# The last batch's noise arithmetic in a two-level mixture kernel, with its temporaries in PSUM

## The diff under test

In the last batch, `noisy` writes t2, t3 and u into the second quarter of bank psQ[0], and a second copy of u, for ScalarE's logarithm alone, into psQ[1]; t0, t1, du, ln and the final sum stay in SBUF. The sum `t1 + 1` is therefore done twice in that batch. In all batches the comparison with 0 and the product behind it go to t2 instead of du. The first two batches keep all temporaries in SBUF.

```diff
--- before.py
+++ after.py
@@ -769,8 +769,7 @@
         home = small("rt_home", [P, E2])
         filling = small("rt_filling", [P, TT])
         lg = small("rt_lg", [P, 2 * HT, 2 * E2])
-        t = [small(f"rt_t{i}", [P, 2 * HT, E2]) for i in range(4)]
-        u, du, ln = (small(f"rt_{n}", [P, 2 * HT, E2]) for n in ("u", "du", "ln"))
+        wide = [small(f"rt_{n}", [P, 2 * HT, E2]) for n in ("t0", "t1", "t2", "t3", "u", "du", "ln")]
         top = small("rt_top", [P, 2 * HT, 8])
         idx = small("rt_idx", [P, 2 * HT, 8], U32)
         idf = small("rt_idf", [P, 2 * HT, 8])
@@ -835,6 +834,13 @@
         ps_t = ctx.enter_context(nc.psum_tensor("sl_psT", [P, 2, 512], F32))
         ps_y = ctx.enter_context(nc.psum_tensor("sl_psY", [P, 512], F32))
         ps_x = ctx.enter_context(nc.psum_tensor("sl_psX", [P, 512], F32))
+        free = psQ[0][:, HALF // 2:HALF].rearrange("p (i t e) -> p i t e", i=8, e=E2)
+        last_u = psQ[1][:, HALF // 2:HALF // 2 + 2 * HT * E2].rearrange("p (t e) -> p t e", e=E2)
+        last_batch = [wide[0], wide[1], *(free[:, i] for i in range(1, 4)), wide[5], wide[6]]
+
+        def temporaries(b):
+            return wide if b < 2 else last_batch
+
         turn_banks = [psX] * (3 * KC) + [psX, *psY]
 
         gates_loaded, gates_step, h_ready, h_hi, h_lo, y_ready, y_used = map(sem, (
@@ -1389,11 +1395,12 @@
                 act.activation(lgT[:], psQ[g % 2][0:4 * E2, 0:HALF], ACT.Copy).then_inc(taken, 1)
 
             def softplus(b):
-                t0, n = BATCHES[b]
+                n = BATCHES[b][1]
+                t0, t1, t2, t3, u, du, ln = temporaries(b)
                 act.wait_ge(magnitude_ready, b + 1)
-                act.activation(t[1][:, 0:n, :], t[0][:, 0:n, :], ACT.Exp, scale=-1.0).then_inc(exp_ready, 1)
+                act.activation(t1[:, 0:n, :], t0[:, 0:n, :], ACT.Exp, scale=-1.0).then_inc(exp_ready, 1)
                 act.wait_ge(u_ready, b + 1)
-                act.activation(ln[:, 0:n, :], u[:, 0:n, :], ACT.Ln).then_inc(ln_ready, 1)
+                act.activation(ln[:, 0:n, :], (u if b < 2 else last_u)[:, 0:n, :], ACT.Ln).then_inc(ln_ready, 1)
 
             def take_ratio(b):
                 t0, n = BATCHES[b]
@@ -1571,35 +1578,40 @@
 
             def noisy(b):
 
-                t0, n = BATCHES[b]
+                at, n = BATCHES[b]
+                t0, t1, t2, t3, u, du, ln = temporaries(b)
                 w, z = slice(0, n), lg[:, 0:n, E2:2 * E2]
-                link(dve.tensor_scalar(t[2][:, w], z, -1.0, None, ALU.mult))
-                dve.tensor_tensor(t[0][:, w], z, t[2][:, w], ALU.max).then_inc(magnitude_ready, 1)
+                link(dve.tensor_scalar(t2[:, w], z, -1.0, None, ALU.mult))
+                dve.tensor_tensor(t0[:, w], z, t2[:, w], ALU.max).then_inc(magnitude_ready, 1)
                 dve.wait_ge(exp_ready, b + 1)
-                dve.tensor_scalar(u[:, w], t[1][:, w], 1.0, None, ALU.add).then_inc(u_ready, 1)
-                dve.wait_ge(u_ready, b + 1)
+                if b < 2:
+                    dve.tensor_scalar(u[:, w], t1[:, w], 1.0, None, ALU.add).then_inc(u_ready, 1)
+                    dve.wait_ge(u_ready, b + 1)
+                else:
+                    dve.tensor_scalar(last_u[:, w], t1[:, w], 1.0, None, ALU.add).then_inc(u_ready, 1)
+                    link(dve.tensor_scalar(u[:, w], t1[:, w], 1.0, None, ALU.add))
                 link(dve.tensor_scalar(du[:, w], u[:, w], 1.0, None, ALU.subtract))
-                link(dve.tensor_scalar(t[2][:, w], du[:, w], 1e-30, None, ALU.max))
-                link(dve.reciprocal(t[3][:, w], t[2][:, w]))
-                link(dve.tensor_tensor(t[3][:, w], t[3][:, w], t[1][:, w], ALU.mult))
-                link(dve.tensor_scalar(du[:, w], du[:, w], 0.0, None, ALU.is_equal))
-                link(dve.tensor_tensor(du[:, w], du[:, w], t[1][:, w], ALU.mult))
-                link(dve.scalar_tensor_tensor(du[:, w], z, 0.0, du[:, w], ALU.max, ALU.add))
+                link(dve.tensor_scalar(t2[:, w], du[:, w], 1e-30, None, ALU.max))
+                link(dve.reciprocal(t3[:, w], t2[:, w]))
+                link(dve.tensor_tensor(t3[:, w], t3[:, w], t1[:, w], ALU.mult))
+                link(dve.tensor_scalar(t2[:, w], du[:, w], 0.0, None, ALU.is_equal))
+                link(dve.tensor_tensor(t2[:, w], t2[:, w], t1[:, w], ALU.mult))
+                link(dve.scalar_tensor_tensor(du[:, w], z, 0.0, t2[:, w], ALU.max, ALU.add))
                 dve.wait_ge(ln_ready, b + 1)
-                link(dve.tensor_tensor(t[3][:, w], ln[:, w], t[3][:, w], ALU.mult))
-                link(dve.tensor_tensor(t[3][:, w], t[3][:, w], du[:, w], ALU.add))
-                link(dve.tensor_tensor(t[3][:, w], t[3][:, w], nz[:, t0:t0 + n, :], ALU.mult))
-                link(dve.tensor_tensor(t[3][:, w], t[3][:, w], lg[:, 0:n, 0:E2], ALU.add))
+                link(dve.tensor_tensor(t3[:, w], ln[:, w], t3[:, w], ALU.mult))
+                link(dve.tensor_tensor(t3[:, w], t3[:, w], du[:, w], ALU.add))
+                link(dve.tensor_tensor(t3[:, w], t3[:, w], nz[:, at:at + n, :], ALU.mult))
+                link(dve.tensor_tensor(wide[3][:, w], t3[:, w], lg[:, 0:n, 0:E2], ALU.add))
 
             def choose(b):
 
                 t0, n = BATCHES[b]
                 w, T = slice(0, n), slice(t0, t0 + n)
                 for i in range(n):
-                    op = dve.max(top[:, i, :], t[3][:, i, :])
+                    op = dve.max(top[:, i, :], wide[3][:, i, :])
                 link(op)
                 for i in range(n):
-                    op = dve.max_index(idx[:, i, :], top[:, i, :], t[3][:, i, :])
+                    op = dve.max_index(idx[:, i, :], top[:, i, :], wide[3][:, i, :])
                 link(op)
                 link(dve.tensor_copy(idf[:, w], idx[:, w]))
                 for r in range(2):
```

## The program it belongs to

```python
def _moe2_ref(x, w_gate, w_noise, noise, w1, w2):   # x: 1536 x 512, 8 experts, hidden 1024
    logits = x @ w_gate
    noise_scale = np.log1p(np.exp(x @ w_noise))
    noisy_logits = logits + noise_scale * noise
    top2 = np.argpartition(-noisy_logits, 2, axis=1)[:, :2]
    top2_l = np.take_along_axis(noisy_logits, top2, axis=1)
    top2_l = top2_l - top2_l.max(-1, keepdims=True)
    top2_w = np.exp(top2_l)
    top2_w /= top2_w.sum(-1, keepdims=True) + 1e-09
    out = np.zeros((N, D), dtype=np.float32)
    for e in range(E):
        for k in range(2):
            mask = top2[:, k] == e
            h = np.maximum(x[mask] @ w1[e], 0.0)
            out[mask] += top2_w[mask, k, None] * (h @ w2[e])
    return out
```

## Where the time went without the edit

| | before |
|---|---|
| median of 3 runs | 1257.29 us (1256.64 to 1258.45) |
| the profiled execution's own time | 1257.86 us |
| its span | 1256.3 us |
| TensorE busy | 1180.2 us (94%) |
| VectorE busy | 535.7 us (43%) |
| ScalarE busy | 419.5 us (33%) |
| GpSimd busy | 585.7 us (47%) |
| mean granted TensorE clock | 0.981 |
| TensorE's share of the chain that ended last | 70% |

### Profiler output for the unedited kernel

How to read it: one execution, slowest core, us unless ns; L and a number is a source line. 1 busy time by engine, 2 the same in 40 slices (tenths; PEclk the granted TensorE clock), 3 DMA queues, 4 the chain that set the end, 5 groups by cost and what they waited for, 6 DMA issues and landing times.

```text
span 1256.3 us, 19748 instructions
## 1 busy us (share of the span) xinstructions
PE 1180.2 (94%) x6254; PEld 1038.7 (83%) x6255; DVE 535.7 (43%) x1153; ACT 419.5 (33%) x855; POOL 585.7 (47%) x294
## 2 busy tenths in 40 slices
PE   5999999996999999999999999997899999999991
PEld 4888888985999999999999998985678888888871
DVE  5999999995222222222222223446341111111112
ACT  2888888884111111111111112222122222222222
POOL 4255454445542222213040405035785996996713
PEclk9999999998999999999999999998899999999996
DMA  4333333230963131221000101023443443443426
GB/s 121 75 94 80 80 90 92 68 108 20 392 234 148 47 110 65 89 116 56 11 33 33 34 34 68 1 109 126 156 137 109 143 153 134 146 144 131 129 91 209
DMA packets 49643, 132.42 MB, mean 105 GB/s; under 512 B 6720, under 2 KB 12864, under 8 KB 46528
## 3 DMA queue, kind: packets, MB, share of 16 engines
q1 hardware_dynamic: 34384, 83.62, 21.0%
q0 software_dynamic: 11184, 40.90, 9.6%
q10 hardware_dynamic: 4032, 7.34, 1.6%
HBM read 73.77 MB, written 44.30 MB: 94 GB/s over the span
## 4 chain that ended last, share of the span: by engine, by line
PE 70%; DVE 2%; POOL 1%; ACT 1%; DMA 1%; issue 1%; ACTq 0%; POOLq 0%; DVEq 0%
PE m_psH L1101 21%; PE m_psY L1118 21%; PE sl_psH L1267 12%; PE sl_psY L1321 12%; PE sl_psT L1304 2%; PE sl_psX L1294 1%; POOL m_raw L1088 1%; PE rt_psQ L1154 0%; DMA m_rest<-sorted_y,rt_level 0%; DVE rt_level L1677 0%; DVE rt_u L1579 0%; PE rt_psX L1142 0%; DVE rt_levelf L1674 0%; DVE sl_hl L1749 0%; POOL m_rest L1088 0%
## 5 line engine op out<-in xcount | busy, mean ns | idle before, releaser
L1369 ACT ACTIVATE m_hh<-m_psH 128x384 fp32r<-128x384 f32 x128 | 63.0, 492 | 442.7 <-PE m_psH L1101 442.7
L1101 PE MATMUL m_psH<-x,m_w1h 128*128 128x384 f32 x1024 | 200.8, 337 | 4.4 <-PEq L131 4.4
L1101 PEld LDWEIGHTS m_psH<-x,m_w1h 128*128 128x128 f32 x1024 | 180.9, 189 | 7.1 <-issue 4.7
L1510 DVE SCALAR_TENSOR_TENSOR m_hl<-m_psH,m_hh 128x384 fp32r<-128x384 f32 x128 | 71.4, 558 | 203.7 <-ACT m_hh L1369 203.7
L1521 DVE SCALAR_TENSOR_TENSOR acc<-m_psY,m_gates,acc 128x512 f32<-128x512 f32 x84 | 63.0, 750 | 146.6 <-PE m_psY L1118 145.6
L91 POOL TENSOR_TENSOR m_w1h<-m_w1raw,one 128x2048 fp32r<-128x2048 f32 x8 | 28.8, 3601 | 190.1 <-PE m_psH L1101 176.7
L1101 PE MATMUL m_psH<-x,m_w1l 128*128 128x384 f32 x512 | 110.0, 336 | 0.0
L1118 PE MATMUL m_psY<-m_w2h,m_hh 128*128 128x512 f32 x384 | 103.9, 392 | 0.0
L1118 PE MATMUL m_psY<-m_w2l,m_hh 128*128 128x512 f32 x384 | 103.3, 391 | 0.0
L1118 PE MATMUL m_psY<-m_w2h,m_hl 128*128 128x512 f32 x384 | 102.9, 390 | 0.0
L370 POOL TENSOR_TENSOR acc<-olow,rnorm 64x384 f32 (+1 forms) x32 | 32.3, 1008 | 144.5 <-DVE olow L677 144.5
(11 more groups left out here) (243 smaller groups left out, 2218.6 us busy)
## 6 DMA issues: line engine op xcount, KB each, us to landing
m_raw<-in_moe_w POOLq DMA_DIRECT2D x27, 1024.0 KB, 5.8
sorted_x<-zero SPq DMA_DIRECT2D x6, 4096.0 KB, 16.9
m_w1raw<-in_moe_w SPq DMA_DIRECT2D x8, 1024.0 KB, 5.0
m_w2raw<-in_moe_w SPq DMA_DIRECT2D x8, 1024.0 KB, 6.4
sl_xrow<-sorted_x SPq DMA_DIRECT2D x28, 256.0 KB, 2.7
sorted_y<-sl_y ACTq DMA_DIRECT2D x28, 256.0 KB, 2.0
k<-kN SPq DMA_DIRECT2D x32, 192.0 KB
m_raw<-in_moe_w SPq DMA_DIRECT2D x5, 1024.0 KB, 5.1
```

Source lines behind the costliest of these rows:

```text
L1101: mm = pe.matmul(psH[fc % 2][:, 0:HALF], w[u][:, c, fc * P:(fc + 1) * P], x[:, b * KC + c, cols], start=n + c == 0, stop=n == 2 and c == K ...
L1369: act.activation(hh[g % 2][:, fc, :], psH[fc % 2][:, 0:HALF], ACT.Relu).then_inc(h_hi, 1)
L1510: dve.scalar_tensor_tensor(hl[g % 2][:, fc, :], psH[fc % 2][:, 0:HALF], 0.0, f(hh[g % 2][:, fc, :]), ALU.max, ALU.subtract).then_inc(h_lo, 1)
```

## On the chip

Run time went down by 0.54%.

| | before | after |
|---|---|---|
| median of 4 runs each | 1256.97 us | 1250.13 us (1247.99 to 1251.46) |
| ratio, 95% interval | | 0.9946 [0.9929, 0.9962] |
| the profiled execution's own time | 1257.86 us | 1251.46 us |
| its span | 1256.3 us | 1249.9 us |
| TensorE busy | 1180.2 us | 1177.3 us |

The change made the kernel 6.8 us faster, with an interval of 4.8 to 8.9 us. The forecast was 4.1 us. The mean granted clock is lower after, but not through the stretch that changed: in the first 31 us it was 1.00 before and 0.78 after, from there to 860 us 1.00 in both.

A forecast was written before the change was run, and what follows sets the result against it. The prediction took TensorE's 7.24 us wait for sl_xl as the bound where the change acts. The sum ending 4.8 us earlier, less 0.2 and about 0.5, gave 4.1: 1257.3 - 4.1 = 1253.2 us, range 1250.6 to 1255.8.

The forecast's parts named there:

- VectorE and GpSimd excluding each other when VectorE's operands are all in SBUF: Last batch's noise arithmetic: 128x24 sum (4.99 us) and maximum (1.93 us) wait for GpSimd; an operand or result in PSUM avoids it.
- The maximum's 1.75 us buys nothing: Last batch's noise arithmetic: shortening the maximum gains nothing, since ScalarE's exponential starts only at 864.31, behind a relu.
- The strongest way to no gain: First sum's contiguous SBUF read alone waits for GpSimd, ending at 869.6 again; about 1257.6 us; no separate chance given.
- 0.7 us set against the gain: Last batch's noise arithmetic: one added operation costs 0.2 us, eleven more touching PSUM about 0.5, up to 0.04 each.
- I count no clock gain: TensorE behind its wait for sl_xl: it restarts after a gap of about 3 us, with nothing counted for its clock.
- Later collisions of VectorE with GpSimd, left unchanged: Behind the changed stretch: some later collision may move, but GpSimd's split restarts from the same placing, so no change counted.

## Looking back

### Why the prediction was too small

The main cause is as forecast: small VectorE operations stood behind GpSimd's large ones, and with an operand or result in PSUM they no longer do. The sum t1 + 1 in the last batch's noise arithmetic went from 4.99 to 0.19 us while GpSimd's subtraction ran as before (4.51 and 4.56 us), and TensorE's wait for the low part of slot 1's rows went from 7.24 to 1.79 us. It is shown from three sides. With only the sum in PSUM, the next SBUF operation waited 4.47 us in its place and nothing was won (ratio 1.0011). With all temporaries in SBUF but GpSimd's two operations on that weight piece given to ScalarE (as two copies), the sum took 0.18 us and the kernel was 4.1 us faster (2.5 to 5.8). And with GpSimd's split moved behind its scatter, the noise arithmetic was free, but the collision came back in VectorE's later small operations, up to 4.99 us each, and the kernel was 0.75% slower. The forecast fell short in its sum: it counted no gain of TensorE's clock (1.90 us in the traces) and set 0.7 us against the gain where about 0.1 us was lost.

The Trainium skill, "SBUF — State Buffer", section "Who interferes with whom", says that VectorE and GpSimd share one pair of SBUF ports, held for a whole instruction, and that VectorE needs it with two SBUF inputs or in its two-port modes, which copies, casts and operations with a scalar can enter. The trace agrees: a maximum of two SBUF operands took 1.93 us and a scalar sum 4.99 us beside GpSimd, and 0.18 or 0.19 us each with an operand or result in PSUM or with GpSimd idle.

Point by point:

- "VectorE and GpSimd excluding each other when VectorE's operands are all in SBUF." Too wide: in the kernel before the multiplication by -1, from SBUF to SBUF beside GpSimd, took 0.18 us, and in the changed kernel the three MAX8 searches did 0.29 us together. What waited was the maximum, the sum, and the cast behind the noise arithmetic. This cost the forecast nothing, since the sum was among them.
- "The maximum's 1.75 us buys nothing." Right: ScalarE's exponential stayed behind its relu. It started 2.66 us after the copy of the logits before (864.31 - 861.65) and 2.54 after (863.06 - 860.52), 0.12 us sooner.
- The strongest way to no gain, that the sum's read of SBUF alone waits for GpSimd. It did not. The sum itself was over before GpSimd's subtraction began (863.50 and 863.87), but the comparison with 0, which reads contiguous SBUF and writes PSUM too, started at 864.63, in the middle of it, and took 0.19 us: a result in PSUM was enough.
- 0.7 us set against the gain, for one added operation and slower access to PSUM. Mis-sized: operations with PSUM took 0.18 to 0.19 us against 0.18 in SBUF (the reciprocal 0.32 against 0.30), and the second sum started 0.09 us behind the first, which it does not wait for. From the end of the first sum to the start of sl_xl, the low part of slot 1's rows, it was 2.54 us before and 2.67 after. So sl_xl came 4.80 us earlier, not 4.1.
- "I count no clock gain." This is the larger miss: the wait was taken as about 3 us and the clock as falling all the same. It was 1.79 us (0.7 through sl_xl, 0.66 because the load of slot 1's rows landed later, which a second trace of the changed kernel does not have: 2.35 us, and the pass quick all the same). The granted clock stayed at 1.00 in place of 0.50 for 4.16 us, and the first 24 matmuls took 5.78 us, not 7.68: 1.90 us more. That this pass is slow through the clock was shown by filling most of the 7.24 us with matmuls, which alone made it 5.76 us.
- Later collisions of VectorE with GpSimd, left unchanged. Right in these two traces: of VectorE's later small operations two are long in both, 3.49 and 5.10 us before, 3.39 and 5.09 after, with a wait of TensorE of 1.01 us behind them both times.

4.80 and 1.90 make 6.70 us in the traces, against 6.8 measured. That they are so near is partly chance: the two spans differ by 6.4 us, with 1.13 us won ahead of this stretch and 1.4 lost at the end, and the interval of the measurement (4.8 to 8.9) holds 4.80 as well. How much of the 1.90 us stands in an average execution stays open: in a second measurement of the change the gain was 5.3 us (3.3 to 7.3); filling the gap alone moved the median by nothing that could be measured (ratio 1.0003, 0.9984 to 1.0022); with three operations added to the noise arithmetic, which made it 0.68 us longer, the first pass became slow while another became quick; and the kernel that won 4.1 us with GpSimd's two operations at ScalarE had the slow pass.

### What to carry to other kernels

A VectorE operation of 24 elements that takes microseconds, and ends where a GpSimd operation ends, was here waiting for GpSimd. Then every small operation of that chain that can wait (here maximum, scalar operation and cast) needs an operand or result outside SBUF, or GpSimd needs another time; freeing one, or moving GpSimd's work onto another chain of small operations, only moves the wait. Where a wait of TensorE gets shorter, look also at the granted clock of the matmuls behind it, for they may win as well.

### What the runs showed of the hardware

A VectorE operation can end behind a GpSimd operation whose row starts later. In the kernel before, the sum's row starts at 864.57 and GpSimd's subtraction at 865.00, yet the sum ends at 869.56, just behind the subtraction (869.51). The changed kernel still has such a pair in `order_rows`: the cast starts first, takes 5.09 us, and ends at 912.57, when GpSimd's operation (907.91 + 4.62) has ended at 912.53. GpSimd was issuing a DMA when each of the two began, which may be what held them; that was not tried. In the VectorE timeline of the changed kernel:

```profile
907.48 5.09 DVE L1689 CAST rt_level<-rt_order 128x12 uint32<-128x12 f32 x1
```

And in its GpSimd timeline:

```profile
907.14 0.74 POOL L1045 DMA_DIRECT2D m_raw<-in_moe_w  x1
...
907.91 4.62 POOL L1075 TENSOR_TENSOR m_w2l<-m_raw,m_w2h 128x2048 fp32r<-128x2048 f32 x1
```

TensorE's clock also differed behind equal waits: 24 matmuls behind a wait of 2.25 us took 7.30 to 7.34 us in six traces and 5.72 and 5.74 us in two others. Nor does the longer wait mean the slower pass: behind 1.72 us they took 7.37 us (in the kernel with the gap filled), behind 2.35 us 5.76 (in the second trace of the changed kernel).
